# Group 0 in two parts, group 1 inverted whole on VectorE, and loads and weight splits in another order

## The edit

Group 0's merges and cross products run in two parts (PART): quarters 0 and 1 first, quarters 2 and 3 behind, between the products of the first two. merge_t makes only the two of four 16-row blocks that are read. Rows of identity products (keep_busy) stand in new places and numbers. Group 1 is inverted whole on VectorE (MERGED is 1), its three merges on TensorE are gone, and its steps are spread over the chain of group 0 and the gates of the first units. The grams of group 2 move from between the steps of group 0's chain to behind it and between the units 3 and 5. The splits of the first two weight blocks move forward on ScalarE, and loads of chain and gram rows and of weights are reordered. Group 2's inversion starts later (4.6 in place of 5.4 quarters ahead).

```diff
-MERGED = 2
+MERGED = 1
...
-MERGE1 = (3, 5, 7)
...
+        PART = [(0, 0, NU // 2), (0, NU // 2, NU), (1, 0, NU)]
...
             load_norm(2)
-            load_gram(2 * GB + 2)
             load_chain(2)
             load_chain(3)
+            load_gram(2 * GB + 2)
             load_gram(2 * GB + 3)
-            load_gram(2 * GB + 4)
-            load_gram(2 * GB + 5)
+            units_to(2)
             load_chain(4)
             load_chain(5)
+            units_to(5)
+            load_gram(2 * GB + 4)
+            units_to(7)
+            load_gram(2 * GB + 5)
             units_to(LEAD)
...
-                for u in range(NU):
-                    for a in quads:
+                for u in range(lo, hi):
+                    for a in quads[::2]:
                         m = e.matmul(bank[a, QC * u:QC * u + QC], XH[g % 2][a, u, HC:C],
                                      ident[a, a.start:a.start + QC], start=True, stop=True)
...
             e.wait_ge(gram_sb, GB)
-            keep_busy(8, hbank[0])
-            merge_1(0, hbank[0])
-            merge_2(0, hbank[0])
+            keep_busy(36, hbank[0])
             e.wait_ge(gram_sb, 2 * GB)
-            merge_t(0, ybank[2])
-            first_cross_a()
-            keep_busy(8, ybank[1])
+            merge_1(0)
+            keep_busy(7, hbank[1])
+            merge_2(0)
+            keep_busy(3, hbank[1])
+            first_cross_a(0)
+            merge_t(0)
+            keep_busy(6, ybank[1])
             e.wait_ge(mt_raw, GQ)
-            first_cross_b()
-            keep_busy(8, ybank[1])
-            for q in range(0, GQ, 2):
-                for r in (q, q + 1):
-                    update_product(r)
-                gram_to(2 * GB + q, ybank[0])
-                for r in (q, q + 1):
-                    output_and_state(r)
-                gram_to(2 * GB + q + 1, ybank[0])
-                keep_busy(4, ybank[1])
-                if q + 2 < GQ:
-                    for r in (q + 2, q + 3):
-                        state_product(r)
-                for r in (q, q + 1):
-                    transpose_y(r)
-                keep_busy(8, ybank[1])
+            first_cross_b(0)
+            merge_1(1)
+            keep_busy(4, ybank[0])
+            update_product(0)
+            update_product(1)
+            merge_2(1)
+            output_and_state(0)
+            output_and_state(1)
+            merge_t(1)
+            first_cross_a(1)
+            state_product(2)
+            transpose_y(0)
+            state_product(3)
+            transpose_y(1)
+            first_cross_b(1)
+            update_product(2)
+            update_product(3)
+            take(ybank[1])
+            keep_busy(4, ybank[1])
+            output_and_state(2)
+            output_and_state(3)
+            gram_to(2 * GB, ybank[0])
+            keep_busy(6, ybank[1])
+            transpose_y(2)
+            transpose_y(3)
+            gram_to(2 * GB + 1, ybank[1])
+            for i in range(2):
+                units_to(3 + 2 * i)
+                gram_to(2 * GB + 2 + i, state_banks[i])
             e.wait_ge(gram_sb, 3 * GB)
-            for i, merge in enumerate((merge_1, merge_2, merge_t)):
-                units_to(MERGE1[i])
-                merge(1, Q)
             units_to(LEAD - 2)
...
+            first_cross_b(0)
+            split_w(0)
+            update_out(0)
+            update_out(1)
+            merged_x(1)
+            split_w(1)
+            output(0)
...
-                    a, b = GQ * g - (5.4 if g == 2 else 4.6), GQ * g - 0.9
+                    a, b = GQ * g - 4.6, GQ * g - 0.9
...
-                                if inv_at[0] == 1:
-                                    fill_share(1, 0.90 + 0.10 * (at[0] + more), 20)
-                                else:
-                                    fill_at(phase_of(at[0]) + more / 5)
+                                fill_share(1, 0.40 + 0.60 * (at[0] + more) / (LEAD - 2), 25)
...
+            merge_1(1)
+            for r in (0, 1):
+                fill_share(1, 0.08 + 0.02 * r)
+                state(r)
+            for r in (0, 1):
+                fill_share(1, 0.12 + 0.04 * r)
+                state_product(2 + r)
+                fill_share(1, 0.14 + 0.04 * r)
+                transposed(r)
+            for r in (0, 1):
+                fill_share(1, 0.26 + 0.03 * r)
+                state(2 + r)
+            for r in (0, 1):
+                fill_share(1, 0.33 + 0.03 * r)
+                transposed(2 + r)
...
             units_to(LEAD - 2)
+            finish(1)
```

More of the change, by code:

```diff
@@ L131, in gated_delta_then_two_mlps @@
         Q = bank("Q")
+        state_banks = [PR[:, i, :] for i in range(2)]
         con_ld, kq_ld, v_ld = sem("con_ld"), sem("kq_ld"), sem("v_ld")
@@ L230, in values, with columns, merge_bank, turn_bank @@
             return vn2 if second(q) else vn
[L232 to L238, removed]
+        PART = [(0, 0, NU // 2), (0, NU // 2, NU), (1, 0, NU)]
+        def columns(bank, k):
+            g, lo, hi = PART[k]
+            return bank[:, QC * lo:QC * hi].rearrange("p (u c) -> p u c", c=QC)
+        def merge_bank(k):
+            return (hbank[0], ybank[1], Q)[k]
+        def turn_bank(k):
+            return (ybank[2], ybank[0], Q)[k]
+        def merged_or(q, sem_merged, sem_whole):
+            g = q // GQ
+            if g < MERGED:
+                return (sem_merged, q // 2 + 1 if g == 0 else 3)
+            return (sem_whole, g - MERGED + 1)
+        def first_of(q):
+            return q % GQ == 0 or q == GQ // 2
+        def coupling(q, first):
+            if q < GQ // 2:
+                return [first[:, i, 128 * q:128 * q + 128] for i in range(2)]
+            return [ybank[1][:, 256 * i + 128 * (q - 2):256 * i + 128 * (q - 2) + 128] for i in range(2)]
         def batches(ap, q):
@@ L373, in state_product @@
                 e.wait_ge(yt_sb, q if q >= GQ else q - 1)
-                e.wait_ge(x12_sb, q + 1)
+                e.wait_ge(x12_sb, q + 1 if q >= GQ else 2)
                 P, rows = rooms(q)[0], rows_of(q)
@@ L403, in chain_tensor, with merge_1 @@
             quads = [slice(HC * i, HC * i + HC) for i in range(4)]
-            def merge_1(g, bank):
-                e.wait_ge(x16_rdy, g + 1)
-                take(bank)
-                for u in range(NU):
+            def merge_1(k, blocks=None):
+                g, lo, hi = PART[k]
+                bank = merge_bank(k)
+                blocks = blocks or range(lo, hi)
+                if blocks[0] == lo:
+                    e.wait_ge(x16_rdy, g + 1)
+                    take(bank)
+                for u in blocks:
                     for a in quads:
@@ L412, in merge_1, with merge_2, merge_t @@
                                      start=True, stop=True)
[L413 to L421, removed]
+                if blocks[-1] == hi - 1:
+                    m.then_inc(m1_mm, 1)
+                    filled(bank, m1_sb, k + 1)
+            def merge_2(k, blocks=None):
+                g, lo, hi = PART[k]
+                bank = merge_bank(k)
+                blocks = blocks or range(lo, hi)
+                if blocks[0] == lo:
+                    take(bank)
+                    e.wait_ge(t16_rdy, g + 1)
+                    e.wait_ge(m1_sb, k + 1)
+                for u in blocks:
                     for a in quads:
                         m = e.matmul(bank[a, QC * u:QC * u + QC], TH[a, u, :], Fm[a, u, :], start=True, stop=True)
-                m.then_inc(m2_mm, 1)
-                filled(bank, xm_rdy, g + 1)
-            def merge_t(g, bank):
+                if blocks[-1] == hi - 1:
+                    m.then_inc(m2_mm, 1)
+                    filled(bank, xm_rdy, k + 1)
+            def merge_t(k):
+                g, lo, hi = PART[k]
+                bank = turn_bank(k)
                 take(bank)
-                e.wait_ge(xm_rdy, g + 1)
-                for u in range(NU):
-                    for a in quads:
+                e.wait_ge(xm_rdy, k + 1)
+                for u in range(lo, hi):
+                    for a in quads[::2]:
                         m = e.matmul(bank[a, QC * u:QC * u + QC], XH[g % 2][a, u, HC:C],
@@ L435, in merge_t, with first_cross_a, first_cross_b @@
                 m.then_inc(mt_mm, 1)
-                filled(bank, tm_rdy, g + 1)
-            def first_cross_a():
-                e.wait_ge(xm_rdy, 1)
+                filled(bank, tm_rdy, k + 1)
+            def first_cross_a(k):
+                e.wait_ge(xm_rdy, k + 1)
                 e.wait_ge(gram_sb, 2 * GB)
-                for q in range(GQ):
+                if k:
+                    take(ybank[1])
+                for q in (2 * k, 2 * k + 1):
+                    for i in range(2):
+                        for p in range(NP):
+                            for a in (0, 64):
+                                u = unit_of(q, i, p)
```

(154 more changed lines are left out.)

## What the kernel has to compute

```python
for t in range(S):
    kt, vt, bt = (k_n[:, :, t], v[:, :, t], beta[:, :, t, None])
    y[:, :, t] = np.einsum('bhd,bhde->bhe', q[:, :, t], state)
    v_old = np.einsum('bhde,bhd->bhe', state, kt)
    state = state + bt[:, :, :, None] * np.einsum('bhd,bhe->bhde', kt, vt - v_old)
...
x = np.ascontiguousarray(attn_out.transpose(0, 2, 1, 3)).reshape(B * S, H * D)
x = _moe_ref(x=x, **moe_kwargs)      # h = x @ w_in, g = h, 0 or (h+1)^2/4, g @ w_out
return _moe2_ref(x=x, **moe2_kwargs) # h = x @ w_in, g = h * clip(h+3, 0, 6) / 6, g @ w_out
```

## Baseline

| what | value |
|---|---|
| median of 3 runs | 1095.81 us |
| lowest and highest | 1093.64 and 1100.32 us |
| the profiled execution's own time | 1087.66 us |
| span of the profile | 1085.8 us |
| TensorE matmul busy | 1030.5 us (95%) |
| VectorE busy | 637.1 us (59%) |
| ScalarE busy | 475.4 us (44%) |
| GpSimd busy | 110.4 us (10%) |
| granted TensorE clock, mean | 0.978 |

### Its profile

One profiled execution on the slowest core, in us unless ns is written; L12 is line 12 of the kernel. 1 busy time (PEld: TensorE's weight loads), 2 busy tenths in 40 slices (PEclk: granted clock), 3 DMA queues, 4 the chain that ended last, 5 costly groups with the idle time before them and its releaser, 6 DMA issues.

```text
span 1085.8 us, 27093 instructions
## 1 busy us (share of the span) xinstructions
PE 1030.5 (95%) x12112; PEld 842.1 (78%) x12112; DVE 637.1 (59%) x1178; ACT 475.4 (44%) x900; POOL 110.4 (10%) x86
## 2 busy tenths in 40 slices
PE   6598789899999999999999999999999999999998
PEld 6487667777777777787787788888888888888886
DVE  7455598868776875777343455644544545444443
ACT  6245555555455555444544366432322332232322
POOL 1203223300000001000000044300000000000000
PEclk8689899999999999999999999999999999999999
DMA  8036454666666555565565488100000000000000
GB/s 312 4 120 219 156 209 151 217 232 180 189 175 196 174 166 154 158 174 165 167 182 150 133 289 273 34 1 0 30 1 30 1 30 1 1 30 1 30 1 29
DMA packets 44051, 129.21 MB, mean 119 GB/s; under 512 B 5408, under 2 KB 6048, under 8 KB 43936
## 3 DMA queue, kind: packets, MB, share of 16 engines
q1 hardware_dynamic: 43936, 127.49, 37.2%
HBM read 110.17 MB, written 17.30 MB: 117 GB/s over the span
## 4 chain that ended last, share of the span: by engine, by line
PE 86%; DVE 5%; ACT 4%; issue 2%; DMA 2%; SPq 0%; POOL 0%; ACTq 0%; DVEq 0%
PE ybank L1386 7%; PE ybank L1391 7%; PE ybank L1387 7%; PE ybank L574 5%; PE HB L559 5%; PE HB L560 4%; PE HB L561 4%; PE ybank L575 4%; PE ybank L579 4%; PE HB L1372 4%; PE HB L1373 4%; PE HB L1371 4%; PE Q L506 2%; DMA wraw<-w_mlp 2%; PE PR L1373 2%
## 5 line engine op out<-in xcount | busy, mean ns | idle before, releaser
L1465 DVE SCALAR_TENSOR_TENSOR gf<-ua,ub 128x512 f32<-128x512 f32 x96 | 66.5, 693 | 196.0 <-ACT ub L1424 196.0
L574 PE MATMUL ybank<-ghi,wpair 128*128 128x512 f32 x240 | 101.5, 423 | 10.2 <-DVE ghi L1117 7.4
L559 PE MATMUL HB<-xhi,wpair 128*128 128x512 f32 x240 | 100.0, 417 | 0.0
L1114 DVE TENSOR_TENSOR gf<-ua,HB 128x512 f32<-128x512 f32 x80 | 54.5, 681 | 74.4 <-ACT ua L802 73.9
L560 PE MATMUL HB<-xlo,wpair 128*128 128x512 f32 x240 | 94.9, 395 | 0.0
L561 PE MATMUL HB<-xhi,wpair 128*128 128x512 f32 x240 | 94.8, 395 | 0.0
L575 PE MATMUL ybank<-ghi,wpair 128*128 128x512 f32 x240 | 94.7, 394 | 0.0
L1423 ACT ACTIVATE ua<-HB 128x512 f32<-128x512 f32 x48 | 28.7, 598 | 141.4 <-PE HB L1373 141.4
L800 ACT ACTIVATE ua<-HB 128x512 f32<-128x512 f32 x80 | 47.7, 596 | 95.7 <-PE HB L561 95.3
L1470 DVE TENSOR_TENSOR glo<-gf,ghi 128x512 fp32r<-128x512 f32 x112 | 85.2, 761 | 3.9
L1386 PE MATMUL ybank<-ghi,w2hi 128*128 128x512 f32 x216 | 84.1, 389 | 0.0
(11 more groups left out here) (223 smaller groups left out, 2313.0 us busy)
## 6 DMA issues: line engine op xcount, KB each, us to landing
wpair<-wsplit SPq DMA_DIRECT2D x160, 384.0 KB, 3.2
kc<-chain_in SPq DMA_DIRECT2D x24, 896.0 KB, 6.5
wraw<-w_mlp SPq DMA_DIRECT2D x32, 384.0 KB, 5.0
wsplit<-wpair SPq DMA_DIRECT2D x16, 768.0 KB, 5.3
kblk<-k_block SPq DMA_DIRECT2D x6, 768.0 KB, 6.2
out_t<-x SPq DMA_DIRECT2D x6, 768.0 KB, 3.3
kg<-gram_in SPq DMA_DIRECT2D x16, 256.0 KB, 3.3
x<-gram_in SPq DMA_DIRECT2D x2, 768.0 KB, 6.1
```

The lines of the kernel that those rows point to most:

```text
L559: e.matmul(hbank[F % 2][:, :], wh[:, 0, c], xhi[x][:, k, :], start=k == 0, stop=False)
L574: e.matmul(ybank[k][:, :], wh[:, 1, c], ghi[F % 2][:, :], start=f == 0, stop=False)
L1465: e.scalar_tensor_tensor(gi[:, :], ua[i][:, :], 6.0, ub[i][:, :], ALU.min, ALU.mult)\
```

## Expected

Behind the first 240 us or so TensorE was taken as the bound, so changes in the head carry to the end. 16 + 16 - 19 = 13 us off took the median from 1095.8 to 1083 us, range 1068 to 1097.

## Timing with the edit

Run time went up by 0.89%.

The change made the kernel slower: 1102.89 us median (1097.89 to 1104.71, 20 runs) against 1092.34 us (1085.93 to 1101.11, 20 runs) before, ratio 1.0089 with a 95% interval of 1.0070 to 1.0108. The profiled execution of after has a span of 1098.9 us, 13.1 more than before. The medians differ by 10.6 us: the profiled execution of before (1087.66 us) lies near the low end of its runs, so a difference between two single profiles is good to some 3 us only.

A forecast was written before the change was run, and what follows sets the result against it.

The forecast's parts named there:

- Group 0's chain, 16 us earlier: Head, group 0 in two parts: merges overlap copies, four grams leave the path; first hidden unit near 76 us, 16 us earlier.
- Group 1's merges, 16 us: Stretch of the first units: three merges leave TensorE, 14.8 us busy and idle, counted as 16 us won with the lower clock.
- VectorE as the bound, 19 us charged: First ten units: group 1's inversion between gates makes VectorE the bound; 19 us of TensorE waits, partly for group 2's later inversion.
- 0.584 and 0.473 us for a pair: Group 1's whole inversion on VectorE: 31 pairs of steps at these times, 33 us, with transposes on top.
- The way to the other side: VectorE behind throughout tile 0, TensorE's clock lowered by gaps: loss past 32 us, about 1102 us; slower by over 1%: 0.12.

## Afterwards

### Why the prediction was wrong

The prediction was 1083 us, 13 us faster, as the sum of three terms: 16 us won in group 0's chain, 16 us won by group 1's merges leaving TensorE, 19 us lost to waits for VectorE. The kernel came out 10 us slower.

**The main cause of the slowdown is group 1's whole inversion on VectorE, with the schedule that it brings: VectorE gets more work than it has time for behind the first unit, and TensorE waits.** From 100 to 140 us VectorE is busy 38.5 of the 40 us, 25.0 before, and from 92 to 235 us TensorE waits 24.3 us for it, 7.2 before. Put alone on the kernel before, in place of the merges on TensorE, it made the kernel 15 to 17 us slower (ratio 1.0156, 1.0107 to 1.0206), more than the whole change did (1.0089, 1.0070 to 1.0108). What the rest of the change earns back is some 5 to 7 us by the timed runs and 3 by the profiles, so its size is not sure. The opposite test agrees: in the changed kernel, with half the columns of group 2's inversion left out on VectorE and nothing else touched, the loss was gone within the interval (1.0007, 0.9973 to 1.0042), and with half of group 1's columns left out 6 to 7 us came back. Group 1 merged on TensorE again, with the rest as changed, gave back only 3 to 6 us (1097.24 us), because the merges then took 11 us more than in the kernel before.

**Group 0's chain, 16 us earlier: this is the first step that failed.** The first hidden unit was to start near 76 us; it started at 93.06, 0.6 us later than before. The estimate took the old chain as steps that hop between engines, with waits that a second part could fill. TensorE's waits in it, from 33.47 to 92.43 us, read otherwise (releaser, total us, times, longest; "issue" is a wait for nothing that the profile shows):

```profile
PE HB L423 <- issue: 2.8, 2, 1.8
PE ybank L433 <- issue: 2.5, 2, 1.8
PE HB L411 <- issue: 1.7, 1, 1.7
PE ybank L357 <- ACT KO L705: 1.3, 2, 0.8
```

With the smaller rows, 8.8 us were "issue" and only 3.0 us were waits for other engines; in the rest TensorE was at work. Nor did all four grams leave the path: two of them still stand ahead of the first hidden unit (2.3 us of TensorE). TensorE's busy time from 36 to 92 us, before and after (busy us and count, granted clock, DMA share, GB/s):

```profile
36.00:92.00 56.00, 44.19 (x1574) 0.77 0.25 84
36.00:92.00 56.00, 50.97 (x1572) 0.63 0.17 56
```

The two parts did fill gaps, 6.8 us of them, but TensorE's busy time grew by the same 6.8 us. The clock is what differs: before, it was at half level (granted clock 0.50) from 36 to 62 us and full from there; after, it was at half level from 44 to 84 us. The first update products, the same 32 matmuls, before and after:

```profile
66.33 1.14 PE L506 MATMUL Q<-vn,XH 64*64 64x48 f32 x32 [0.31 <-issue]
54.42 1.95 PE L554 MATMUL Q<-vn,XH 64*64 64x48 f32 x32
```

They came 12 us earlier, but then the second part's merges stood between them and the end, at half clock. By the ratio of these two rows, the 18.9 us that TensorE was busy from 62 to 84 us would be some 8 us shorter at full clock; that is an estimate, as no run held the clock up there. Doubling one row of identity products (keep_busy, whose result nobody reads) raised the clock for ten microseconds, and the first unit stayed at 93.28. Idle time does not explain the half clock from 48 to 64 us in the changed kernel, where TensorE was busy without a gap (busy us and count of TensorE's matmuls, its weight loads, VectorE, ScalarE, GpSimd, then the granted clock, DMA share, GB/s):

```profile
48.00:52.00 4.00, 4.00 (x177) 3.78 (x178) 1.29 (x7) 1.14 (x4) 0.00 (x0) 0.50 0.38 104
52.00:56.00 4.00, 4.00 (x73) 3.74 (x67) 1.62 (x2) 0.99 (x2) 2.76 (x1) 0.50 0.27 100
56.00:60.00 4.00, 4.00 (x176) 3.87 (x174) 0.00 (x0) 1.01 (x3) 0.00 (x0) 0.50 0.01 4
60.00:64.00 4.00, 4.00 (x140) 3.91 (x141) 2.10 (x3) 2.06 (x4) 2.83 (x2) 0.50 0.29 46
```

The identity products were about as much work in the chain before (12.1 us) as after (12.0), but after the change a part of them lay on the path: with the six later rows left out the first unit came at 88.6 us and the kernel took 1095.04 us (ratio 1.0040, 5 us less). Group 1's inversion steps, which VectorE does within this chain, did not hold it in the changed kernel: with group 1 merged again the first unit came at 93.53 us, with half its columns left out at 93.58. In the old chain they did: put alone on the kernel before, they moved the first unit from 92.43 to 97.99 us.

**Group 1's merges, 16 us: right.** They are gone from TensorE's stream, 14.8 us of busy time and waits. Whether the rest, counted for a lower clock, was won can't be told apart.

**VectorE as the bound, 19 us charged: right in kind and near in the waits, too small as a whole.** From the first hidden unit to group 2's first update product the stretch grew from 146.9 to 159.7 us although the 14.8 us of merges had left it. That is some 28 us of new cost in place of 19. TensorE's longer waits for VectorE are 17 us of it. The sum left out two grams of group 2 that moved into the stretch (3.1 us of TensorE, and 2.4 us of wait for their copies on ScalarE) and a lower clock (0.91 over the stretch in place of 0.95); the rest was not taken apart. Up to the second coupling product of group 1's first quarter, the last that waits for group 1's inversion, the stretch is 1 us longer with the merges gone, so some 16 us of the new cost lie there; behind it, where group 2's inversion is pressed into what is left, are 11.5 us (112.7 against 101.2). The prediction charged a part of its 19 us for that and did not say how much. The first step of group 2's inversion, before and after:

```profile
122.85 1.95 DVE L988 STREAM_TRANSPOSE Nb<-KD 128x1024 f32<-128x1024 f32 x1
144.07 2.11 DVE L1072 STREAM_TRANSPOSE Nb<-KD 128x1024 f32<-128x1024 f32 x1
```

In the changed kernel group 1's last step ends at 141.7 us, so group 2's could hardly start sooner. But the schedule would not have let it: with half of group 1's columns left out, group 1 ended at 136.7 and group 2 still started at 141.2. How much of the loss an earlier place in the program would win back was not tested.

How one gate (the operations between a hidden unit and its project unit) gets late is seen in the timelines of VectorE and, last line, of GpSimd in the changed kernel (start us, us, operation):

```profile
98.19 0.69 DVE L1198 TENSOR_TENSOR gf<-ua,HB 128x512 f32<-128x512 f32 x1 [5.28 <-ACT ua L874]
98.80 0.41 DVE L1100 TENSOR_TENSOR prod<-Nb,Tb 128x252 f32<-128x252 f32 x1
99.24 1.92 DVE L1104 TENSOR_TENSOR Tb<-Tb,prod 128x252 f32<-128x252 f32 x1
101.19 0.42 DVE L1100 TENSOR_TENSOR prod<-Nb,Tb 128x255 f32<-128x255 f32 x1
101.65 0.42 DVE L1104 TENSOR_TENSOR Tb<-Tb,prod 128x255 f32<-128x255 f32 x1
102.00 0.42 DVE L1201 CAST ghi<-gf 128x512 fp32r<-128x512 f32 x1
```

```profile
98.97 1.91 POOL L1343 TENSOR_TENSOR wpair<-wraw,wpair 128x768 fp32r<-128x768 f32 x1 [34.56 <-ACT wpair L866]
```

Between the gate's first operation and its second stand four steps of the inversion, 3.1 us. One of them lasts 1.92 us in place of 0.42, and ends 0.3 us after GpSimd's weight split (100.88). TensorE waits 5.04 us for that second operation. From 98 to 128 us five such steps of 1.8 to 2.0 us stand in VectorE's timeline, each beside a split of 1.8 to 2.1 us. The Trainium skill says in "SBUF — State Buffer", section "Who interferes with whom", that a VectorE instruction with two SBUF inputs contends with a GpSimd instruction that reads SBUF, and that the port pair they share is an exclusive lock; the trace agrees, 1.92 us beside a split of 1.91. The prediction's 0.584 and 0.473 us for a pair were means over such blocked steps and free ones, without a look at which gate they would stand in.

**The way to the other side** that the prediction named, VectorE behind in the whole first tile with the loss past 32 us and a time of about 1102 us, is what came in time, 1102.89 us, though by another sum: the new cost in that stretch was some 28 us and not 32, and the 16 us of group 0 were missing. That the number fits is luck. The range to 1097 us did not hold the result.

### What to carry to other kernels

Work that moves from the busiest engine to one at 60% of the span is free only where that engine has room: count its load in the stretch where the work lands, together with the next piece of work that is put behind it. A chain is shortened by running it in parts only as far as its busiest engine really waits for the others, so read that engine's busy time, its clock and what ended its waits before an overlap is counted as a gain. Filler that is to keep a clock up is work on the path as soon as its inputs are ready before the filler ends.

### What the runs showed of the hardware

In the changed kernel TensorE's granted clock stayed at half level (1.2 GHz) from 48 to 64 us, in which the profile shows it busy 4.00 of every 4.00 us, with products of 32x32 and 64x64 blocks, the end of a row of 11 identity matmuls and a row of 8. With the first row made longer, 23 matmuls (4.72 us) were followed by full clock (2.4 GHz) from 51 us; it was back at half by 63 us, after a stretch of 3 us with 1.22 us of work. Why the first stretch didn't raise it is open.

Streams of hundreds of 32x32 matmuls make TensorE wait for "issue", and not by a fixed amount: 2.1 and 3.0 us within the first two merges of group 1 before, 4.3 and 6.3 us for the same products behind group 0 in two parts. In two such streams the waits stand 128 matmuls apart (between waits of 1.08 and 5.22 us in group 1's second merge behind group 0 in two parts, between 0.96 and 1.82 us in group 0's second merge before). What lengthened them was not tested.
